# Locality-hashed attention with two mixture-of-experts layers: the hash bits of K and Q computed together, in two row tiles of the array

## The chip, the cores and the metric

The kernel runs on one core of one Trainium2 chip. The metric is device time in microseconds (us) of one execution. All arithmetic of the reference is done in the one launch.

## The reference, cut to what matters

Three stages follow one another: attention over hashed buckets, a mixture of experts with one expert per token, and one with two experts per token. Only the attention is touched by the change:

```python
# q, k, v: (2, 8, 768, 64) float32; proj: (64, 6)
q_bits = (np.einsum('bhsd,dk->bhsk', q, proj) > 0).astype(np.int64)
k_bits = (np.einsum('bhsd,dk->bhsk', k, proj) > 0).astype(np.int64)
q_bucket = np.sum(q_bits * 2 ** np.arange(6), axis=-1)      # 64 buckets
k_bucket = np.sum(k_bits * 2 ** np.arange(6), axis=-1)
mask = q_bucket[:, :, :, None] == k_bucket[:, :, None, :]
scores = np.where(mask, np.matmul(q, k.transpose(0, 1, 3, 2)) / 8, -1e9)
attn = softmax(scores)                                       # (2, 8, 768, 768)
out = np.matmul(attn, v)
```

The attention output, 1536 tokens of 512 values, goes through `_moe_ref` and then `_moe2_ref`, each with 8 experts of 512 x 1024 x 512.

## The kernel before

**Pairs and steps.** The 16 heads are worked in 8 pairs (`PAIRS`, index n). A pair has 12 steps (`STEPS = 2 * QC`, index s; QC is 6): each is 128 queries of one head against all 768 keys. Within step s of pair n TensorE issues, in `main(n)` (L1153 on): the scores of step s + 2 (`score`, L1106: 4 matmuls, two over 512 keys and two over the other 256), the 6 transposes of the probabilities of step s (`transpose_probs`, L1115), and the products with V of the half pair before (`times_v`, L1129), 2 matmuls a step, each recorded as two passes, 4 matmuls in steps 1 and 7, none in steps 0 and 6. In steps 1 and 7 the result of a half pair is turned back into rows of tokens (`back`, L1142). So the step that starts with a score is followed by transposes and, mostly, by V.

**The other engines.** In each step ScalarE moves four transposed blocks from PSUM (`evac_ta`, L495), takes the exponentials of step s + 2 (`exp_block`, L488), and does one extra item: `q_high` (L474) in steps 2 and 3, `q_again` (L479) in 4 and 5, `evac_o` (L500) at the head of steps 0 and 6. `evac_o` copies the finished V product of a half pair from bank OB to SBUF and raises `o_ev`. VectorE takes the minimum of the scores (`max_block`, L743 and L747), copies two transposed blocks (`evac_tb`, L753), and prepares the next pair (`prepare`, L779 on): `k_high` (L716) in step 2, `k_low` (L720) in steps 3 and 5, `bit_rows` (L735) in steps 4 and 6, `q_low` (L726) in 8 and 9. In steps 1 and 7 it also runs `weigh` (L758 to L769).

**The hash bits.** `bits(n, j)` (L1096) is called for the next pair in step 3 (K, j = 0) and step 5 (Q, j = 1), between the scores and the transposes. It projects 1536 rows of 64 values as 3 matmuls of 64 x 32 against 64 x 512. Each takes one third t of the rows and writes 32 partitions, so the three lie in three column tiles of the array; as float32 each is carried out in two passes, which gives 6 recorded matmuls. The operands lie in partitions 0 to 63, though the inputs are stored twice, in partitions 0 to 63 and 64 to 127. Both K and Q write PSUM bank XB, which `back` also uses; `back` in step 7 therefore waits for both masks. (Only for the first pair K writes OB.) `bit_rows` then turns 76 partitions x 512 signs into the additive mask rows in SBUF and raises `mask_done`.

**Getting the bits into the operands.** `place_bits` (L240), on SyncE's queue, waits for `mask_done` and issues three DMAs for K and three for Q, which raise `bits_in`. The first score of the next pair, issued in step 10, waits for all six (`operands_ready`). Behind them on SyncE's queue stand the load of V and, after the last `q_low`, the loads of K and Q two pairs on.

**The first pair** has more to do in its steps: VectorE normalises the expert embedding in step 1 (`norm_emb`), TensorE transposes it into bank OB in step 4 (L1173), and VectorE copies it out in step 6 (`back_weights`, L806 to L812). TensorE waits for that (`emb_T`) at the end of step 6, because OB then takes the V products.

**Order.** Each engine's order is written out by hand; there is no planner. Semaphores carry all dependencies.

Of the kernel before, what the change touches and what calls it, by code (L numbers as in the profile page):

```python
# [15 lines left out]
def attention_moe_kernel(nc, qT, kT, v, proj, expert_emb, tau, m1_w1, m1_w2,  # L16
# [4 lines left out]
    B, H, S, D = v.shape  # L21
    BITS = proj.shape[1]
# [3 lines left out]
    QC = S // P  # L26
# [30 lines left out]
    with ctx:  # L57
# [213 lines left out]
        @block.sync  # L271
        def _(sp):
            def load_rows(n):
                b, hp, i = n // HP, n % HP, n % 2
                for name, src, landed in (("K", kT, k_in), ("Q", qT, q_in)):
                    sp.dma_start(rows_in[name][i][:], src[b, hp]).then_inc(landed[i], 16)

            def load_v(n):
                b, hp = n // HP, n % HP
                sp.dma_start(vv[n % 2][:].rearrange("p h c d -> p h (c d)"),  # L280
                             v_src[b, :, 2 * hp:2 * hp + 2, :]).then_inc(v_in[n % 2], 16)

            sp.dma_start(proj_raw[0:D, :], proj).then_inc(c_proj, 16)
            load_rows(0)
            place_bits(sp, 0, 0)
            place_bits(sp, 0, 1, (2,))
            sp.wait_ge(bits_in, 96)
            load_rows(1)
            load_v(0)
            load_v(1)  # L290
            sp.dma_start(tau_sb[:], tau.rearrange("(o a) -> o a", o=1).partition_broadcast(P)).then_inc(c_tau, 16)
            for i, w in enumerate((w_gate, w_noise)):
                sp.dma_start(gate_w[:, :, i * NX:(i + 1) * NX], w.rearrange("(k p) e -> p k e", p=P)).then_inc(c_in, 16)
            sp.dma_start(noise_sb[:].rearrange("p (b c) e -> p b (c e)", b=B),
                         noise.rearrange("(b p c) e -> p b (c e)", b=B, p=P)).then_inc(c_in, 16)

            def load_chunk(w1, w2, e, E, c):

                G = NCH * E + c
                if G >= RING:  # L300
                    sp.wait_ge(split_hi, G - RING + 1)
                    sp.wait_ge(split_lo, G - RING + 1)
                sp.dma_start(raw_slot(c), chunk_src(w1, w2, e, c)).then_inc(raw_in[c % RING], 16)

            for c in range(RING):
                load_chunk(m1_w1, m1_w2, 0, 0, c)

            def load_x2():
                sp.wait_ge(routed, 1)
                rests = rest_before(sp, 0, NX)  # L310
                for h in range(MTS[0]):
                    sp.wait_ge(LS[0][f"ym_out{h}"], 16 * NX)
                sp.wait_ge(LS[0]["yr_out"], 16 * (rests + 1))
                for t in range(NT):
                    b, c = t // QC, t % QC
                    sp.dma_start(x_sb[:, t, :], x2_dram[b * S:(b + 1) * S, :].rearrange("(p c) n -> p c n", p=P)[:, c, :])                        .then_inc(x2_in[t], 16)

            for n in range(PAIRS):
                if n:
                    place_bits(sp, n, 0)  # L320
                    place_bits(sp, n, 1)
                if n >= 2:
                    sp.wait_ge(pv_ps, 2 * (n - 1))
                    load_v(n)
                if n + 2 < PAIRS:
                    sp.wait_ge(lo_done, 4 * (n + 1))
                    sp.wait_ge(q2_done, 2 * (n + 1))
                    load_rows(n + 2)
            for E in range(2 * NX):
                for c in range(RING if E == 0 else 0, NCH):  # L330
                    if E == NX + 1 and c == RING:
                        load_x2()
                    load_chunk((m1_w1, m2_w1)[E // NX], (m1_w2, m2_w2)[E // NX], E % NX, E, c)
# [337 lines left out]
        def _(dve):  # L671
# [27 lines left out]
            def bit_operands():  # L699
                dve.wait_ge(k_ready, 1)  # L700
                link(v_.tensor_scalar(lane_low[:], lane_i[:], 31, None, ALU.bitwise_and))
                link(v_.tensor_copy(lane_f[:], lane_low[:]))
                link(v_.tensor_scalar(bit_floor[:, 0:1], lane_f[:], BITS - 0.5, -TINY, ALU.is_gt, ALU.mult))
                link(v_.tensor_scalar(bit_floor[:, 1:2], lane_f[:], BITS - 0.5, -TINY, ALU.is_lt, ALU.mult))
                dve.wait_ge(c_proj, 16)
                for j in range(2):
                    for i in range(2):
                        v_.tensor_scalar(proj_two[0:D, j, i * BITS:(i + 1) * BITS], proj_raw[0:D, :],
                                         1.0 if i != j else -1.0, None, ALU.mult).then_inc(proj_done, 1)

            bit_operands()
# [16 lines left out]

            def bit_rows(n, j):

                name, bank, top = "KQ"[j], XB if n or not j else OB, 2 * 32 + UP
                dve.wait_ge(bits_ps, 2 * n + j + 1)
                if n:
                    dve.wait_ge(bits_in, 96 * n)
                v_.tensor_scalar(row_bits[name][0:top, :], ps[0:top, bank, :], bit_floor[0:top, 1 - j:2 - j],  # L735
                                 MASK if j else 1.0, ALU.is_gt, ALU.mult).then_inc(mask_done, 1)
# [42 lines left out]
            def prepare(n, s):  # L779
                if s == 2:  # L780
                    k_high(n, 0)
                    k_high(n, 1)
                elif s in (3, 5):
                    k_low(n, s // 2 - 1)
                elif s in (4, 6):
                    bit_rows(n, s // 2 - 2)
                elif s in (8, 9):
                    q_low(n, s - 8)

# [24 lines left out]
            def main(n):  # L814
                for s in range(STEPS):
                    if s + 2 < STEPS:
                        max_block(n, s + 2)
                    elif n + 1 < PAIRS:
                        max_block(n + 1, s + 2 - STEPS)
                    evac_tb(n, s)  # L820
                    if n + 1 < PAIRS:
                        prepare(n + 1, s)
                    if n and s % QC == 1:
                        weigh(n - 1, s // QC)
                    if n == PAIRS - 1 and s in LOW_AT:
                        first_low(LOW_AT.index(s))
                    if n == 0 and s == 1:
                        norm_emb()
                    if n == 0 and s == 6:
                        back_weights()  # L830
                    if n == 0 and s == 9:
                        split_gate()
                    if n == 0 and s == 10:
                        token_parts()
# [247 lines left out]
        def _(pe):  # L1082
# [1 line left out]
            pe.wait_ge(k_ready, 1)  # L1084
            pe.wait_ge(proj_done, 4)

            def bits(n, j):

                name, bank, i = "KQ"[j], XB if n or not j else OB, n % 2
                pe.wait_ge((k_in, q_in)[j][i], 16 * (n // 2 + 1))  # L1090
                if n:
                    pe.wait_ge(mask_done, 2 * n + j)
                if n >= 2:
                    pe.wait_ge(x_part, 4 * (n - 2) + 2)
                for t in range(3):
                    last = te.matmul(ps[32 * t:32 * (t + 1), bank, :], proj_two[0:D, j, :],  # L1096
                                     rows_in[name][i][0:D, t * GW:(t + 1) * GW], start=True, stop=True)
                last.then_inc(bits_ps, 1)

            def score(n, s):  # L1100
                cq, head, b = s // 2, s % 2, n % 2
# [16 lines left out]
            def times_v(n, hf, kc):  # L1118
                b = n % 2
                if kc == 0:  # L1120
                    blocks = STEPS * n + (hf + 1) * 2 * HALF
                    pe.wait_ge(pta_ev, blocks + 1)
                    pe.wait_ge(ptb_ev, blocks + 1)
                    if n or hf:
                        pe.wait_ge(o_ev, 2 * n + hf)
                    if hf == 0:
                        pe.wait_ge(v_in[b], 16 * (n // 2 + 1))
                for head in range(2):
                    last = te.matmul(ps[head * D:(head + 1) * D, OB, 0:HALF * P], vv[b][:, head, kc, :],  # L1129
                                     probsT[hf][:, kc, head, :], start=(kc == 0), stop=(kc == QC - 1))  # L1130
# [22 lines left out]
            def main(n):  # L1153
                for s in range(STEPS):
                    if s + 2 < STEPS:
                        score(n, s + 2)
                    elif n + 1 < PAIRS:
                        operands_ready(n + 1, s + 2 - STEPS)
                        score(n + 1, s + 2 - STEPS)
                    if n + 1 < PAIRS and s in (3, 5):  # L1160
                        bits(n + 1, s // 2 - 1)
                    transpose_probs(n, s)
                    if n and s % QC == 1:
                        back(n - 1, s // QC)
                    for kc in PV_AT.get(s % QC, ()):
# [4 lines left out]
                    if n == 0 and s == 4:  # L1170
# [2 lines left out]
                            last = te.transpose(ps[:, OB, kk * NX:(kk + 1) * NX], emb[:, kk * P:(kk + 1) * P],  # L1173
                                                ident[0:NX, 0:NX])
                        last.then_inc(emb_ps, 1)
                    if n == 0 and s == 6:
                        pe.wait_ge(emb_T, 2)

            for j in range(2):
                bits(0, j)  # L1180
            for s in range(2):
                operands_ready(0, s)
                score(0, s)
# [205 lines left out]
```

## Time and profile before

| What | us |
|---|---|
| median of 3 runs | 863.29 |
| lowest and highest of them | 862.42, 864.1 |
| the profiled execution's own time | 863.07 |
| its span, first to last instruction | 861.3 |
| TensorE busy, share of the span | 789.0, 92% |
| VectorE busy | 502.4, 58% |
| ScalarE busy | 413.2, 48% |
| GpSimd busy | 241.3, 28% |

The profile is one execution on one core. Busy times count an engine's own work, not its waits, and matmuls overlap in the array, so a busy TensorE need not be at its peak. A timeline row gives the start, the time from the first start to the last end of a run of like instructions, the engine, the line, what is written from what, the shapes and the count; in square brackets stands the idle time before it and what ended that. The attention takes about the first third of the span.

### The profile page before, as it was taken

The page shows a single profiled execution, that of the slowest core. Times are in us where ns is not written, and L with a number is a line of the kernel's source. Part 1 is how long each engine was busy: PE and PEld are TensorE (multiplying, and loading weights), DVE is VectorE, ACT ScalarE, POOL GpSimd, SP SyncE. Part 2 cuts the span into 40 slices and gives each one's busy share as a digit, 9 for nine tenths or more (in the row PEclk, how much of TensorE's full clock was granted, in tenths as well). Part 3 has the DMA queues.
Part 4 walks back from the last instruction along what each step waited for, and adds up shares of the span by engine and source line. Part 5 has one row for each costly group of instructions (what it writes and reads, how often), then busy time and mean ns, then how long its engine had stood idle before and what let it go on. Part 6 is the DMA issues. An engine that isn't in the chain of part 4 may idle for free.

```text
span 861.3 us, 13754 instructions
## 1 busy us (share of the span) xinstructions
PE 789.0 (92%) x5200; PEld 623.6 (72%) x5200; DVE 502.4 (58%) x868; ACT 413.2 (48%) x681; POOL 241.3 (28%) x234
## 2 busy tenths in 40 slices
PE   4899999999999489999999863999999999999996
PEld 2566666666665378888888743879798998889795
DVE  4777777778777776666666356716163653446121
ACT  4667767768778454544444150515152442425110
POOL 2000000000000143334442101737363554637241
PEclk9899999999999699999999985999999999999999
DMA  4522521140002486666665531736353654446110
GB/s 167 204 75 67 182 96 47 56 169 27 4 23 68 152 273 220 209 217 224 210 214 191 195 119 40 235 107 198 113 178 130 236 174 159 129 180 184 39 40 37
DMA packets 48455, 120.35 MB, mean 140 GB/s; under 512 B 9586, under 2 KB 11656, under 8 KB 48112
## 3 DMA queue, kind: packets, MB, share of 16 engines
q1 hardware_dynamic: 35488, 87.21, 30.6%
q0 software_dynamic: 10432, 25.48, 9.0%
q10 hardware_dynamic: 2448, 6.46, 2.0%
q8 instruction: 60, 0.98, 0.5%
q14 instruction: 27, 0.22, 0.1%
HBM read 104.09 MB, written 16.61 MB: 140 GB/s over the span
## 4 chain that ended last, share of the span: by engine, by line
PE 85%; DVE 6%; DMA 3%; ACT 2%; issue 2%; POOL 1%; ACTq 0%; SPq 0%; POOLq 0%; DVEq 0%
PE ps L1280 25%; PE ps L1298 24%; PE ps L1106 9%; PE ps L1129 8%; PE ps L1115 7%; PE ps L1096 2%; PE ps L1268 2%; PE ps L1326 2%; PE ps L1342 2%; PE ps L1142 2%; DMA raw<-in_moe_w 1%; DVE row_low L743 1%; PE ps L1225 1%; DVE oh_lo L927 1%; PE ps L1193 1%
## 5 line engine op out<-in xcount | busy, mean ns | idle before, releaser
L608 ACT ACTIVATE w_hi<-raw 128x1024 fp32r<-128x1024 f32 x120 | 125.2, 1055 | 99.1 <-PE ps L1280 64.5
L966 DVE TENSOR_TENSOR w_lo<-raw,w_hi 128x1024 fp32r<-128x1024 f32 x120 | 145.6, 1226 | 42.1 <-ACT w_hi L608 41.6
L1298 PE MATMUL ps<-xTm_hi,w_hi 128*128 128x224 f32 (+1 forms) x512 | 156.9, 306 | 5.5 <-ACT xTm_hi L600 3.1
L1298 PE MATMUL ps<-xTm_hi,w_lo 128*128 128x224 f32 (+1 forms) x512 | 155.8, 304 | 0.0
L1298 PE MATMUL ps<-xTm_lo,w_hi 128*128 128x224 f32 (+1 forms) x512 | 155.8, 304 | 0.0
L376 POOL DMA_INDIRECT xm<-x_tokens,ids x40 | 41.6, 1041 | 347.7 <-DVE ids L932 328.4
L1280 PE MATMUL ps<-w_hi,hT_hi 128*128 128x512 f32 (+1 forms) x320 | 128.6, 402 | 3.0 <-DVE hT_lo L976 3.0
L1280 PE MATMUL ps<-w_hi,hT_lo 128*128 128x512 f32 (+1 forms) x320 | 125.5, 392 | 0.0
L1280 PE MATMUL ps<-w_lo,hT_hi 128*128 128x512 f32 (+1 forms) x320 | 125.1, 391 | 0.0
L743 DVE TENSOR_REDUCE row_low<-ps 128x1 f32<-128x768 f32 x96 | 91.7, 955 | 45.1 <-PE ps L1106 44.4
L1106 PEld LDWEIGHTS ps<-K,Q 128*128 128x128 f32 (+1 forms) x384 | 67.7, 197 | 63.8 <-issue 34.1
L488 ACT ACTIVATE probs<-ps,exp_in 128x768 f32<-128x768 f32 x96 | 95.2, 992 | 23.6 <-DVE exp_in L747 23.4
L1298 PEld LDWEIGHTS ps<-xTm_hi,w_hi 128*128 128x128 f32 x512 | 97.1, 190 | 10.0 <-issue 5.8
L1106 PE MATMUL ps<-K,Q 128*128 128x512 f32 (+3 forms) x384 | 96.7, 375 | 7.9 <-DMA Q<-row_bits_Q 4.0
L1298 PEld LDWEIGHTS ps<-xTm_lo,w_hi 128*128 128x128 f32 x512 | 97.2, 190 | 0.1
L1298 PEld LDWEIGHTS ps<-xTm_hi,w_lo 128*128 128x128 f32 x512 | 97.2, 190 | 0.0
L1115 PE MATMUL ps<-ident,probs 128*128 128x128 f32 x576 | 82.0, 279 | 1.2 <-ACT probsT L495 0.9
L495 ACT ACTIVATE probsT<-ps 128x512 f32<-128x512 f32 x96 | 57.0, 594 | 52.4 <-PE ps L1115 51.7
L619 ACT ACTIVATE hT_hi<-ps 128x384 fp32r<-128x384 f32 (+1 forms) x96 | 48.6, 507 | 65.4 <-PE ps L1298 65.4
L1129 PE MATMUL ps<-probsT,v 128*64 128x384 f32 x384 | 79.9, 513 | 0.0
L1115 PEld LDWEIGHTS ps<-ident,probs 128*128 128x128 f32 x576 | 65.7, 142 | 16.9 <-issue 16.4
L1280 PEld LDWEIGHTS ps<-w_hi,hT_hi 128*128 128x128 f32 (+1 forms) x320 | 58.5, 183 | 16.4 <-DVE hT_lo L976 4.0
(218 smaller groups left out, 978.1 us busy)
## 6 DMA issues: line engine op xcount, KB each, us to landing
raw<-in_moe_w SPq DMA_DIRECT2D x128, 512.0 KB, 4.7
rows_K<-in_k SPq DMA_DIRECT2D x8, 768.0 KB, 4.3
rows_Q<-in_q SPq DMA_DIRECT2D x8, 768.0 KB, 5.7
v<-in_v SPq DMA_DIRECT2D x8, 384.0 KB, 3.3
out<-zero_row ACTq DMA_DIRECT2D x1, 3072.0 KB, 14.4
x_tokens<-x_sb ACTq DMA_DIRECT2D x2, 1536.0 KB, 6.0
x_sb<-x_tokens SPq DMA_DIRECT2D x12, 256.0 KB, 5.3
xm<-x_tokens,ids POOLq DMA_INDIRECT x40, 3.5
```

The costliest lines, as they stand in the source:

```text
L376: return g.indirect_dma_start(out=dst, out_offset=None, in_=rows, in_offset=bass.IndirectOffsetOnAxis(ap=idx, axis=0), bounds_check=rows.s ...
L488: a.activation(probs[s % 2][:], ps[:, sc:sc + 2, :].rearrange("p a n -> p (a n)")[:, 0:S], ACT.Exp, bias=exp_in[:, s % 2, 1:2], scale=exp_ ...
L495: a.activation(probsT[hf][:, 0:NA, head, cq * P:(cq + 1) * P], ps[:, PTA, 0:NA * P].rearrange("p (c n) -> p c n", n=P), ACT.Copy).then_inc ...
L608: a.activation(w_hi[E % 2][:, c, :], raw[:, c % RING, :], ACT.Copy).then_inc(split_hi, 1)
L619: a.activation(hT_hi[:, FC * i:FC * (i + 1), 0:TW], ps[:, n % UP_BANKS, 0:FC * TW].rearrange("p (k n) -> p k n", n=TW), ACT.Relu).then_inc ...
L743: v_.tensor_reduce(lows[:, 1:2], ps[:, sc:sc + 2, :].rearrange("p a n -> p (a n)")[:, 0:S], AX.X, ALU.min)\
L966: v_.tensor_tensor(w_lo[E % 2][:, c, :], raw[:, c % RING, :], w_hi[E % 2][:, c, :].bitcast(f32), ALU.subtract).then_inc(split_lo, 1)
L1106: last = te.matmul(ps[:, bank, 0:hi - lo], opd[a_][b][0:rows, head, cq * P:(cq + 1) * P], opd[b_][b][0:rows, head, lo:hi], start=(i == 0), ...
L1115: last = te.transpose(ps[:, bank, i * P:(i + 1) * P], probs[s % 2][:, kc * P:(kc + 1) * P], ident[:])
L1129: last = te.matmul(ps[head * D:(head + 1) * D, OB, 0:HALF * P], vv[b][:, head, kc, :], probsT[hf][:, kc, head, :], start=(kc == 0), stop=( ...
L1280: last = te.matmul(ps[0:rows, bank, :], x_[:, fc, h * P:h * P + rows], w_[par][:, c, w], start=(fc == 0 and i == 0), stop=(fc == KF - 1 an ...
L1298: last = te.matmul(ps[:, n % UP_BANKS, j * TW:(j + 1) * TW], w_[par][:, kk, f], x_[:, kk, 0:TW], start=(kk == 0 and m == 0), stop=(kk == K ...
```

## The change

`bits` is called once for the next pair, in step 6 after the transposes, and issues the six matmuls of K and Q alternately. Q's projection operands move to partitions 64 to 127, so that K and Q lie in different row tiles of the array, and Q writes bank OB instead of XB. The waits follow: the bits now wait for both inputs, for the masks of the pair before, for `x_part` as before and, from the third pair's bits on, for `o_ev` of the V product that leaves OB in the same step; for the second pair they wait for `emb_T`. The first V product of a pair waits for both masks. VectorE makes both masks in step 6 instead of one each in 4 and 6, and `back_weights` moves from step 6 to step 5. The projection is loaded twice, into both halves of the partitions.

```diff
-            sp.dma_start(proj_raw[0:D, :], proj).then_inc(c_proj, 16)
+            for half in range(2):
+                sp.dma_start(proj_raw[half * D:(half + 1) * D, :], proj).then_inc(c_proj, 16)
...
-                dve.wait_ge(c_proj, 16)
+                dve.wait_ge(c_proj, 32)
                 for j in range(2):
+                    rows = slice(j * D, (j + 1) * D)
                     for i in range(2):
-                        v_.tensor_scalar(proj_two[0:D, j, i * BITS:(i + 1) * BITS], proj_raw[0:D, :],
+                        v_.tensor_scalar(proj_two[rows, j, i * BITS:(i + 1) * BITS], proj_raw[rows, :],
                                          1.0 if i != j else -1.0, None, ALU.mult).then_inc(proj_done, 1)
...
             def bit_rows(n, j):
-                name, bank, top = "KQ"[j], XB if n or not j else OB, 2 * 32 + UP
+                name, bank, top = "KQ"[j], (XB, OB)[j], 2 * 32 + UP
...
-                elif s in (4, 6):
-                    bit_rows(n, s // 2 - 2)
+                elif s == QC:
+                    bit_rows(n, 0)
+                    bit_rows(n, 1)
...
-                    if n == 0 and s == 6:
+                    if n == 0 and s == 5:
                         back_weights()
...
-            def bits(n, j):
-
-                name, bank, i = "KQ"[j], XB if n or not j else OB, n % 2
-                pe.wait_ge((k_in, q_in)[j][i], 16 * (n // 2 + 1))
-                if n:
-                    pe.wait_ge(mask_done, 2 * n + j)
+            def bit_tile(n, j, t):
+                rows = slice(j * D, (j + 1) * D)
+                return te.matmul(ps[32 * t:32 * (t + 1), (XB, OB)[j], :], proj_two[rows, j, :],
+                                 rows_in["KQ"[j]][n % 2][rows, t * GW:(t + 1) * GW], start=True, stop=True)
+
+            def bits(n):
+
+                for j in range(2):
+                    pe.wait_ge((k_in, q_in)[j][n % 2], 16 * (n // 2 + 1))
+                pe.wait_ge(mask_done, 2 * n)
                 if n >= 2:
                     pe.wait_ge(x_part, 4 * (n - 2) + 2)
+                    pe.wait_ge(o_ev, 2 * (n - 1))
+                else:
+                    pe.wait_ge(emb_T, 2)
                 for t in range(3):
-                    last = te.matmul(ps[32 * t:32 * (t + 1), bank, :], proj_two[0:D, j, :],
-                                     rows_in[name][i][0:D, t * GW:(t + 1) * GW], start=True, stop=True)
-                last.then_inc(bits_ps, 1)
+                    last = [bit_tile(n, j, t) for j in range(2)]
+                last[0].then_inc(bits_ps, 1)
+                last[1].then_inc(bits_ps, 1)
...
                     if hf == 0:
                         pe.wait_ge(v_in[b], 16 * (n // 2 + 1))
+                        if n + 1 < PAIRS:
+                            pe.wait_ge(mask_done, 2 * (n + 2))
...
-                    if n + 1 < PAIRS and s in (3, 5):
-                        bits(n + 1, s // 2 - 1)
                     transpose_probs(n, s)
+                    if n + 1 < PAIRS and s == QC:
+                        bits(n + 1)
...
-                    if n == 0 and s == 6:
-                        pe.wait_ge(emb_T, 2)
 
             for j in range(2):
-                bits(0, j)
+                pe.wait_ge((k_in, q_in)[j][0], 16)
+                for t in range(3):
+                    first = bit_tile(0, j, t)
+                first.then_inc(bits_ps, 1)
```

## Rows read from the trace of the kernel before

**Rows 1.** The page, chain that ended last: share of the span by engine

```profile
PE 85%; DVE 6%; DMA 3%; ACT 2%; issue 2%; POOL 1%; ACTq 0%; SPq 0%; POOLq 0%; DVEq 0%
```

**Rows 2.** Timeline of TensorE, pair 3 from step 3 to step 8

```profile
127.14 0.97 PE L1106 MATMUL ps<-K,Q 128*128 128x512 f32 x4
128.04 1.06 PE L1096 MATMUL ps<-rows_K,proj_two 64*32 64x512 f32 x6
129.03 0.88 PE L1115 MATMUL ps<-ident,probs 128*128 128x128 f32 x6
...
130.63 0.97 PE L1106 MATMUL ps<-K,Q 128*128 128x512 f32 x4
...
132.98 0.98 PE L1106 MATMUL ps<-K,Q 128*128 128x512 f32 x4
...
136.48 0.98 PE L1106 MATMUL ps<-K,Q 128*128 128x512 f32 x4
137.30 0.82 PE L1115 MATMUL ps<-ident,probs 128*128 128x128 f32 x6
137.87 0.94 PE L1106 MATMUL ps<-K,Q 128*128 128x512 f32 x4
138.87 0.85 PE L1115 MATMUL ps<-ident,probs 128*128 128x128 f32 x6
139.79 0.97 PE L1142 MATMUL ps<-back_w,o_sb 128*128 128x144 f32 x6
...
142.13 0.97 PE L1106 MATMUL ps<-K,Q 128*128 128x512 f32 x4
```

**Rows 3.** Line L1096: durations in ns (min/median/max), starts, shapes

```profile
L1096 PE MATMUL ps<-rows_K,proj_two x48: 589/613/1057, 7.6 to 224.8; 64*32 64x512 f32 x48
```

**Rows 4.** Timeline of ScalarE, pair 3, steps 4 to 6

```profile
132.83 0.99 ACT L488 ACTIVATE probs<-ps,exp_in 128x768 f32<-128x768 f32 x1 [0.15 <-DVE exp_in L747]
...
136.06 0.99 ACT L488 ACTIVATE probs<-ps,exp_in 128x768 f32<-128x768 f32 x1
...
137.03 0.83 ACT L479 ACTIVATE Q<-rows_Q 64x768 fp32r<-64x768 f32 x1
137.76 0.47 ACT L500 ACTIVATE o_sb<-ps 128x384 f32<-128x384 f32 x1
```

**Rows 5.** Timeline of VectorE, pair 3, steps 5 to 7

```profile
136.13 0.94 DVE L720 TENSOR_TENSOR K<-rows_K,K 64x768 fp32r<-64x768 f32 x1
137.50 0.96 DVE L743 TENSOR_REDUCE row_low<-ps 128x1 f32<-128x768 f32 x1 [0.43 <-PE ps L1106]
...
138.91 0.74 DVE L735 TENSOR_SCALAR row_bits_Q<-ps,bit_floor 76x512 f32<-76x512 f32 x1
139.56 0.94 DVE L743 TENSOR_REDUCE row_low<-ps 128x1 f32<-128x768 f32 x1
```

**Rows 6.** Timeline of SyncE's DMA queue, pair 3: the issues that place Q's bits

```profile
139.67 2.23 SPq L240 DMA_DIRECT2D Q<-row_bits_Q  x3
```

**Rows 7.** Chain of waits, start of the kernel: start, us, what

```profile
13.01 2.25 DMA Q<-row_bits_Q
```

**Rows 8.** The page, DMA issues: count, size, median us to landing

```profile
rows_Q<-in_q SPq DMA_DIRECT2D x8, 768.0 KB, 5.7
```

**Rows 9.** Timeline of TensorE, pair 0, steps 5 to 8

```profile
33.45 1.92 PE L1096 MATMUL ps<-rows_Q,proj_two 64*32 64x512 f32 x6 [1.14 <-DVE row_bits_K L735]
...
41.58 0.98 PE L1106 MATMUL ps<-K,Q 128*128 128x512 f32 x4 [2.17 <-DVE back_w L812]
...
43.15 2.73 PE L1129 MATMUL ps<-probsT,v 128*64 128x384 f32 x8
45.81 1.37 PE L1106 MATMUL ps<-K,Q 128*128 128x512 f32 x4
```

**Rows 10.** Timeline of VectorE, pair 0: the first copy of back_weights

```profile
40.44 0.41 DVE L806 COPY back_w<-ident 128x512 f32<-128x512 f32 x1
```

**Rows 11.** Busy us by engine, granted clock, DMA share, GB/s, pair 0

```profile
core 0: us, PE busy (x) PEld busy (x) DVE busy (x) ACT busy (x) POOL busy (x), PEclk, DMA share, GB/s
33.00:36.00 3.00, 2.55 (x9) 0.92 (x10) 1.33 (x3) 1.17 (x3) 0.00 (x0) 0.51 0.12 37
```

## The prediction

> **What bounds the kernel now.** I read the chain that ended last first: 85% of it is TensorE [rows 1], so what TensorE does or waits for in the attention moves the end, provided that what follows is tied to it. It is: the experts need the routed tokens, and the weight buffers are freed by splits issued in the last pair. I take a gain in the attention as passed on whole.
>
> Then TensorE's timeline over steps 3 to 8 of pair 3 [rows 2], one of seven pairs that prepare the next. A step without bits takes 2.35 us (130.63 to 132.98), one with bits 3.49 and 3.50 (127.14 to 130.63, 132.98 to 136.48). So a group of bits costs 1.14 us on the engine that sets the pace, twice a pair. Next the line of the bits [rows 3]: a pass takes 0.61 us, yet six take 1.06 from first start to last end [rows 2], so the three column tiles already run side by side. Last, ScalarE, VectorE and SyncE around step 6 [rows 4 to 6], since the new place has new waits, and the first pair [rows 9 to 11], which differs.
>
> **The change, in a middle pair.** Clock: 0 at the scores of step 3 (127.14). Before, the scores of step 8 start at 142.13, that is 14.99.
>
> 1. *Steps 3 to 5 without bits.* Three steps of 2.36: the scores of step 6 start at 7.08 instead of 9.34. This needs the others to hold the pace. VectorE from its minimum to its third item takes 1.41 (137.50 to 138.91) and `k_low` 0.94 [rows 5], in sum 2.35 plus some 0.03 for the hand-over: just enough. ScalarE from an exponential to `q_again` takes 0.97, from there to its next item 0.73 (137.03 to 137.76) [rows 4], and by the same rates its copy some 0.55: about 2.25, so enough.
>
> 2. *The wait for the V product's bank.* TensorE could issue the bits 0.82 + 0.57 after 7.08 (scores to transposes to the next item, 136.48, 137.30, 137.87) [rows 2], at 8.47. But `evac_o` stands behind `q_again` on ScalarE. The exponential of a step starts 2.20 after its scores (130.63 to 132.83) [rows 2, 4], so in step 5 at 4.72 + 2.20 = 6.92; `q_again` follows 0.97 later, `evac_o` 0.73 later at 8.62, done 0.47 later at 9.09. With 0.11 to reach TensorE the bits start at 9.20: a new idle time of 0.73 us, with the whole of TensorE's queue behind it.
>
> 3. *The bits.* Twelve passes where there were six. No row shows two row tiles at once. Bounds: the advance of one group, 0.99 (128.04 to 129.03), if they overlap entirely, and 1.98 if not at all; less is excluded, as K's three matmuls alone take the first. I take 0.99, since the only concurrency shown is of disjoint tiles [rows 2, 3] and the issue alternates between the new ones. The scores of step 7 start at 10.19. The Trainium skill, TensorEngine Tiling (Array Packing), § Key Properties, states that different tiles can execute weight loads and matmuls in parallel; by it the value is the one taken, and no row here shows it for row tiles.
>
> 4. *The masks.* Both K and Q finish 1.06 after 9.20, at 10.26. VectorE makes K's mask from 10.29, Q's 0.65 later (138.91 to 139.56), done 0.74 after that at 11.68 [rows 5]. `back` waits for both: 11.68 + 0.14 = 11.82. TensorE meanwhile does scores (0.82) and transposes (at most 0.92 to `back`, which includes a wait) [rows 2] and is ready at 11.93 at the latest. So the two masks are covered, with nothing to spare; if the bits or VectorE come later, every microsecond is paid. The new wait of the first V product asks for the same masks behind `back`, so it costs nothing here. The row first: one mask is 0.74 against a full step of TensorE work of 2.35. The Trainium skill, same page, § PSUM Bottleneck, warns that tiling speeds up TensorE but not the evacuation of PSUM. By it the masks would be exposed; by the rows they are just hidden. What exposure would cost is a rival below.
>
> 5. *To step 8.* From `back` to the next scores 2.34 (139.79 to 142.13) [rows 2]: 11.82 + 2.34 = 14.16, against 14.99. **Gain 0.83 a pair**, six pairs (1 to 6): 5.0 us. Of the 1.14 saved by one group gone, 0.73 goes to the new wait and about 0.4 comes back from step 7, where TensorE had lost 0.18 before the transposes (1.00 instead of 0.82) and some 0.25 before `back`.
>
> 6. *The bits' DMAs.* All six now queue on SyncE from 11.03 (K's mask): twice 2.23 [rows 6] puts the last issue's start near 14.8, and landing 2.25 later [rows 7] at 17.0. The scores of step 10 need them at 14.16 + 2 x 2.36 = 18.9. Hidden by 1.9 us. Loads of V and of later rows stand behind them and are needed a pair or more later: nothing.
>
> **The first pair.** K's bits in step 3 stood before a wait for ScalarE, so removing them gains nothing there. Q's bits were held 1.14 us, until K's mask was done, and start at 33.45; from the same time the granted clock is 0.51 [rows 11] of 2.4 GHz, about the lower level of 1.2, and six passes take 1.92 instead of 1.06 [rows 9]. TensorE then waits 2.17 for `back_weights`, and the scores of step 8 start at 45.81, with the V products at 2.73 for eight passes.
>
> New: VectorE is free when it would have begun K's mask, 33.45 - 0.14 - 0.74 = 32.57. Its minimum and copies 1.41, `k_low` 0.94 [rows 5], `back_weights` 1.14 to TensorE's release (40.44 to 41.58) [rows 9, 10]: the bits start at 32.57 + 3.49 = 36.06. Then step 7: 0.99 for the bits, 0.82 and about 0.8 for scores and transposes (the masks, 2.6 after the bits' start as above, end together with these), and about 1.45 for V (2.34 less 0.90 for `back`): 40.1 at the full clock. Gain up to 5.7 us. If the clock is low for the whole stretch, each TensorE item costs about 1.8 times as much (1.92 for 1.06): 4.06 becomes 7.3, and transposes and scores ahead of the bits add about 0.6 to it, in sum 44.0, gain 1.8. Before, the clock fell while TensorE waited for K's mask; the new stretch has its own waits and still less work, so I expect a fall, but fewer items meet it. I take 3.6, between the two.
>
> **The start** has one DMA issue more ahead of the K and Q loads, and Q's first bits may overlap K's. VectorE makes Q's mask only after `k_low`, when those bits were done anyway: 0, between -0.1 and +0.5.
>
> **Sum.** 5.0 + 3.6 = 8.6 us. 863.07 (the profiled execution's own time) - 8.6 = 854.5; it lay 0.22 below the median of 863.29, so I forecast 854.7. Bounds of the terms: middle pairs 4.0 to 5.5, first pair 1.8 to 5.7, start -0.1 to 0.5: 851.9 to 858.0.
>
> **Rivals.**
> A. *The row tiles do not overlap.* The bits take 1.98 on the path; the pair goes from 14.16 to 15.15, 0.16 worse than before, over six pairs 1.0; the first pair keeps 2.6. Net 1.6: 861.7. For: no row shows such overlap. Against: column tiles do overlap. 0.10; half an overlap lands near 858.
> B. *ScalarE or VectorE cannot hold 2.36 a step,* so the bank is released late. If ScalarE's items cost their full durations, 0.99 + 0.83 + 0.6 + 0.19 = 2.6 a step, `evac_o` is 1.0 late by step 6 and the bits wait 1.7: six pairs lose 1.0 each, total gain 2.6: 860.7. Against: back-to-back items start 0.97 and 0.73 apart [rows 4]. 0.09.
> C. *The masks are exposed,* the page's case: VectorE enters step 6 late or the masks wait for each other outside TensorE's cover. At 1.4 a pair (both masks) over seven pairs 9.8 goes: 864.5, slower by 0.14%, so the same. Against: step 4's above [rows 5]. 0.04.
> D. *Slower: the bits arrive late.* Place: the scores of step 10, waiting for the last DMA. It decides once landing takes over 4.1 us from the start of the last issue. Loads of 768 KB land in 5.7 [rows 8]; at that each of seven pairs waits 1.6 longer, 11.2 in all: 865.9. For: six DMAs in one burst, V's load right behind. Against: 2.25 shown at the start [rows 7], and the DMA engines are nearly idle in this stretch of a pair. 0.06.
>
> **Numbers.** Forecast 0.71, A 0.10, B 0.09, C 0.04, D 0.06. A difference of 0.2% (1.7 us) is about what can be told from no change. Faster by more than that: the forecast, B, and half of A, 0.85; the same 0.09; slower 0.06. The range takes in the bounds of the forecast, partial overlap and B.
>
> **What would show it.** In a middle pair: steps 3, 4, 5 at 2.36; the bits twelve passes in about 1.06, after an idle time of about 0.7 released by `evac_o` (L500); `back` right behind the transposes; 14.16 from the scores of step 3 to those of step 8 instead of 14.99. The row bits' DMAs in one burst, with no wait at step 10. In pair 0 one wait, for `back_weights`, and step 8 near 42. Wrong if the twelve passes take about 2 us, if steps 3 to 5 exceed 2.4, if step 10 waits on a DMA, or if the time gained in the attention is missing at the end.

## The result and the profile after

The changed kernel takes 855.3 us in the median of 6 runs (852.46 to 856.62), beside 863.69 us for the kernel before (6 runs on the same chip); the ratio is 0.9903, with a 95% interval of 0.9886 to 0.9921. The interval lies clear of 1: the kernel is faster, by 1.0%. The forecast was 854.7 us in a range of 851.5 to 861.0. The profiled execution took 855.14 us, with a span of 853.3.

Here is a middle pair of the kernel after, from the scores of step 3 (121.72) to those of step 8 (136.01), the same stretch as [rows 2]. The rows are from its timeline, all engines together. The twelve passes of the bits are recorded singly; of the first six and of the last six, the first and the last stand here. Weight loads are left out.

```profile
121.72 0.97 PE L1116 MATMUL ps<-K,Q 128*128 128x512 f32 x4
...
124.07 0.98 PE L1116 MATMUL ps<-K,Q 128*128 128x512 f32 x4
...
126.43 0.98 PE L1116 MATMUL ps<-K,Q 128*128 128x512 f32 x4
...
128.80 0.98 PE L1116 MATMUL ps<-K,Q 128*128 128x512 f32 x4
...
129.62 0.82 PE L1125 MATMUL ps<-ident,probs 128*128 128x128 f32 x6
129.63 0.83 ACT L480 ACTIVATE Q<-rows_Q 64x768 fp32r<-64x768 f32 x1
...
130.36 0.47 ACT L501 ACTIVATE o_sb<-ps 128x384 f32<-128x384 f32 x1
...
130.98 0.59 PE L1092 MATMUL ps<-rows_K,proj_two 64*32 64x512 f32 x1 [0.54 <-ACT o_sb L501]
...
131.01 0.61 PE L1092 MATMUL ps<-rows_Q,proj_two 64*32 64x512 f32 x1
...
131.41 0.59 PE L1092 MATMUL ps<-rows_K,proj_two 64*32 64x512 f32 x1
...
131.47 0.59 PE L1092 MATMUL ps<-rows_Q,proj_two 64*32 64x512 f32 x1
...
131.99 0.98 PE L1116 MATMUL ps<-K,Q 128*128 128x512 f32 x4
...
132.11 0.75 DVE L737 TENSOR_SCALAR row_bits_K<-ps,bit_floor 76x512 f32<-76x512 f32 x1 [0.81 <-PE ps L1092]
...
132.78 0.74 DVE L737 TENSOR_SCALAR row_bits_Q<-ps,bit_floor 76x512 f32<-76x512 f32 x1
132.81 0.82 PE L1125 MATMUL ps<-ident,probs 128*128 128x128 f32 x6
132.89 2.28 SPq L240 DMA_DIRECT2D K<-row_bits_K  x3
...
133.66 0.97 PE L1154 MATMUL ps<-back_w,o_sb 128*128 128x144 f32 x6
...
135.21 2.23 SPq L240 DMA_DIRECT2D Q<-row_bits_Q  x3
...
136.01 0.97 PE L1116 MATMUL ps<-K,Q 128*128 128x512 f32 x4
```

Read it from the top. The steps without bits are 2.35, 2.36 and 2.37 us long. The twelve passes start in two groups of six, the first within 0.03 us and the second within 0.06, and the next scores start 1.01 us after the first pass: one group of six took 0.99 before [rows 2]. Ahead of them TensorE stands idle for 0.54 us, until `evac_o` on ScalarE (130.36, behind `q_again`) has emptied bank OB. `back` starts 0.14 us after Q's mask ends (132.78 + 0.74 = 133.52). The whole stretch is 14.29 us instead of 14.99.

The list of TensorE's waits up to 290 us (us in total, times, longest) has the new one, six times, and no wait for a DMA but that of the first scores. Its lines for these, with that for the projection at the start of the kernel:

```profile
PE ps L1092 <- DVE proj_two L710: 7.8, 1, 7.8
...
PE ps L1116 <- DMA Q<-row_bits_Q: 4.9, 1, 4.9
PE ps L1092 <- ACT o_sb L501: 3.2, 6, 0.5
```

The first pair of the kernel after, TensorE's timeline, beside [rows 9]:

```profile
28.48 0.44 PE L1125 MATMUL ps<-ident,probs 128*128 128x128 f32 x2 [1.07 <-DVE probsT L755]
29.26 0.98 PE L1116 MATMUL ps<-K,Q 128*128 128x512 f32 x4 [0.34 <-ACT probs L489]
30.57 1.51 PE L1125 MATMUL ps<-ident,probs 128*128 128x128 f32 x6 [0.33 <-ACT probsT L496]
...
32.53 1.65 PE L1116 MATMUL ps<-K,Q 128*128 128x512 f32 x4
...
37.94 0.59 PE L1092 MATMUL ps<-rows_K,proj_two 64*32 64x512 f32 x1 [0.20 <-DVE back_w L815]
...
42.21 0.98 PE L1116 MATMUL ps<-K,Q 128*128 128x512 f32 x4
```

VectorE waits for the scores that start at 32.53:

```profile
34.22 0.96 DVE L745 TENSOR_REDUCE row_low<-ps 128x1 f32<-128x768 f32 x1 [1.21 <-PE ps L1116]
```

Busy time by engine, with the granted clock (the figure behind the five busy times, ahead of the DMA share and GB/s) in three stretches of it:

```profile
28.00:33.00 5.00, 3.84 (x17) 2.98 (x18) 4.93 (x11) 4.84 (x9) 0.00 (x0) 0.75 1.00 417
33.00:36.00 3.00, 3.00 (x12) 2.71 (x12) 1.63 (x5) 2.45 (x5) 0.00 (x0) 0.50 0.06 23
36.00:41.00 5.00, 4.61 (x33) 3.13 (x34) 4.83 (x11) 3.65 (x7) 0.00 (x0) 0.87 0.02 5
```

The wait of 2.17 us for `back_weights` is down to 0.20. The transposes at 30.57 already take 1.51 us instead of about 0.8, and the scores at 32.53 take 1.65 instead of 0.98; from 33 to 36 us the granted clock is 0.50, the lower of the two levels (1.2 of 2.4 GHz). So it has fallen earlier than in the kernel before, where the first slow item starts at 33.45. It is back when the bits start at 37.94, whose passes take 0.59 us. Step 8 begins at 42.21 instead of 45.81.

**Where the 8 us came from**, in the two profiled executions, in us. The ends of the stretches are TensorE's: first scores 15.30 and 15.41; step 8 of pair 0 at 45.81 and 42.21; step 8 of pair 6 at 238.41 and 230.18; start of the last `back` at 282.25 and 274.00; end of the span.

| Stretch | before | after | gain |
|---|---|---|---|
| to the first scores | 15.30 | 15.41 | -0.11 |
| first pair, to step 8 | 30.51 | 26.80 | 3.71 |
| six middle pairs | 192.60 | 187.97 | 4.63 |
| last pair | 43.84 | 43.82 | 0.02 |
| both expert layers | 579.05 | 579.3 | -0.25 |

A middle pair is 31.96 us before (scores of step 8 at 142.13 and 174.09) and 31.26 after. Six times 0.70 is 4.2; the remaining 0.4 of the third line is the last of the low clock in the kernel before, whose step 8 of pair 0 takes 2.75 us instead of 2.36.

### The profile page after: what moved, and what is told of

Its sections match the earlier page's. It is cut to its first block, busy times and chain, and to the rows that moved or that the text cites. A ratio compares the mean times of both kernels' runs of the same rounds, so it can differ in the third digit from the quotient of the medians.

```text
span 853.3 us, 13755 instructions
## 1 busy us (share of the span) xinstructions
PE 780.9 (92%) x5200; PEld 624.5 (73%) x5200; DVE 502.1 (59%) x868; ACT 413.4 (48%) x681; POOL 240.4 (28%) x234
## 4 chain that ended last, share of the span: by engine, by line
PE 82%; DVE 7%; ACT 4%; DMA 3%; issue 2%; POOL 1%; SPq 1%; POOLq 0%; DVEq 0%; ACTq 0%
PE ps L1293 26%; PE ps L1311 25%; PE ps L1116 9%; PE ps L1141 7%; PE ps L1125 6%; PE ps L1281 2%; PE ps L1339 2%; PE ps L1355 2%; PE ps L1154 2%; DVE row_low L745 2%; DMA raw<-in_moe_w 1%; ACT probs L489 1%; PE ps L1092 1%; DMA x_sb<-x_tokens 1%; DVE oh_lo L930 1%
```

## The experiments

Times are medians on a chip that also ran the kernel before. There were three chips: one for experiments 1 to 4, where the kernel before took 863.95 us, one for 5 to 7 and the first version of 9 (864.57 us), one for 8 and the other two of 9 (863.73 us). The changed kernel's 855.3 us stand beside 863.69, and the four medians of the kernel before lie within 0.9 us. Medians from different chips are compared with that in mind. "End of the attention" is the start of the last `back` in the profiled execution: 282.25 in the kernel before, 274.00 in the changed one.

**1. One row tile.**

```diff
             def bit_tile(n, j, t):
-                rows = slice(j * D, (j + 1) * D)
+                rows = slice(0, D)
...
-                    rows = slice(j * D, (j + 1) * D)
+                    rows = slice(0, D)
                     for i in range(2):
```

> The changed kernel, but with Q's projection operands and rows read from partitions 0 to 63, as K's are: one row tile, everything else (one place, two banks, alternate issue) kept. Theory (the row tiles overlap, and the bits lie on the path): the twelve passes take 1.98 us to the next scores instead of 1.0, each of the seven pairs that make bits gets 0.9 to 1.0 us longer, in sum 6.3 to 7.0, so about 862, hardly below the kernel before. Rival (the passes overlap in any case, because what limits is the columns' streams): within 1 us of the changed kernel, about 855.

Measured: 860.69 us (12 runs), ratio 0.9958 to the kernel before, interval 0.9937 to 0.9979. TensorE's timeline in a middle pair:

```profile
68.70 1.07 PE L1092 MATMUL ps<-rows_K,proj_two 64*32 64x512 f32 x6 [0.54 <-ACT o_sb L501]
69.55 1.07 PE L1092 MATMUL ps<-rows_Q,proj_two 64*32 64x512 f32 x6
70.55 0.98 PE L1116 MATMUL ps<-K,Q 128*128 128x512 f32 x4
```

Q's passes now start 0.85 us after K's, and the scores 1.85 us after the first, not 1.01. The two banks and the alternate order are kept here, so the overlap is that of the row tiles, and it is on the path. The six middle pairs of this kernel take 192.96 us, against 192.60 before and 187.97 with row tiles: moving the bits to one place gains nothing there by itself. What this kernel still gains over the one before, 3.0 us at the end of the attention (279.21), lies in the first pair. My number for it, 862, was 1.3 too high, since I counted 0.9 to 1.0 in each of seven pairs. It is 0.83 in each of the six middle pairs (192.96 less 187.97, over six), and only 0.22 in the first, whose step 8 starts at 42.43.

**2. ScalarE empties the bank sooner.**

```diff
-                        if s in (4, 5):
-                            q_again(n + 1, s - 4)
+                        if s in (4, 6):
+                            q_again(n + 1, s // 2 - 2)
```

> The changed kernel, with ScalarE's second q_again moved from step 5 to step 6, behind the exponential, so that evac_o is 0.73 us earlier. Theory (the new wait of the bits for evac_o, 0.54 us of idle a pair, is on the path): the wait goes, a middle pair gets 0.5 to 0.7 us shorter, six pairs 3 to 4 us, so about 851.5. Rival (the masks on VectorE set when back may start, whatever the bits wait for, or ScalarE becomes the bound in step 6): less than 1 us gained, about 855.

Measured: 852.12 us (6 runs), ratio 0.986, interval 0.9828 to 0.9893. TensorE:

```profile
67.03 0.82 PE L1125 MATMUL ps<-ident,probs 128*128 128x128 f32 x6
67.77 0.61 PE L1092 MATMUL ps<-rows_K,proj_two 64*32 64x512 f32 x1
```

and ScalarE, whose `evac_o` now follows the exponential of step 5:

```profile
67.03 0.48 ACT L501 ACTIVATE o_sb<-ps 128x384 f32<-128x384 f32 x1
```

The bits follow the transposes by 0.74 us without a wait, and a middle pair takes 30.70 us (step 8 at 42.12 and 72.82), 0.57 less. The attention ends at 270.41, 3.6 us sooner; the medians differ by 3.2. So the wait that the change brought was on the path, and the masks behind it move along.

**3. Not alternated.**

```diff
-                for t in range(3):
-                    last = [bit_tile(n, j, t) for j in range(2)]
-                last[0].then_inc(bits_ps, 1)
-                last[1].then_inc(bits_ps, 1)
+                for j in range(2):
+                    for t in range(3):
+                        last = bit_tile(n, j, t)
+                    last.then_inc(bits_ps, 1)
```

> The changed kernel, with the six matmuls of the bits issued as K, K, K, Q, Q, Q instead of alternately; row tiles and banks kept. Theory (the array starts a matmul as soon as its own tile is free, and weights are fetched ahead): the same 1.0 us to the next scores, the time within 0.5 us of the changed kernel. Rival (the alternate order is what makes the two row tiles overlap, the first passes of Q otherwise wait for the second passes of K): the bits take 1.4 to 1.9 us, 3 to 6 us in sum, so 858 to 861.

Measured: 856.4 us (6 runs), ratio 0.9909, interval 0.9875 to 0.9943, which holds the changed kernel's 0.9903.

```profile
68.48 0.63 PE L1092 MATMUL ps<-rows_K,proj_two 64*32 64x512 f32 x3 [0.54 <-ACT o_sb L501]
68.50 0.63 PE L1092 MATMUL ps<-rows_Q,proj_two 64*32 64x512 f32 x3
68.91 0.63 PE L1092 MATMUL ps<-rows_K,proj_two 64*32 64x512 f32 x3
68.95 0.61 PE L1092 MATMUL ps<-rows_Q,proj_two 64*32 64x512 f32 x3
69.49 0.98 PE L1116 MATMUL ps<-K,Q 128*128 128x512 f32 x4
```

The same 1.01 us to the scores, and the attention ends at 273.83. The alternate order has no part in the gain.

**4. The kernel before with back_weights a step earlier.**

```diff
-                    if n == 0 and s == 6:
+                    if n == 0 and s == 5:
                         back_weights()
```

> The kernel before, with back_weights in step 5 of the first pair instead of step 6, and nothing else of the change. Theory (much of the first pair's 3.6 to 4 us came from the wait of 2.17 us that back_weights caused): 1 to 2 us faster than the kernel before, about 862. Rival (the first pair's gain is that of the bits' place and of the clock alone): no difference, 863.5.

Measured: 861.99 us (12 runs, 858.28 to 862.7), ratio 0.9967, interval 0.9947 to 0.9987: 2.0 us faster. The profiled execution was the fastest of them, with the attention ending at 276.98, and its windows say why:

```profile
28.00:33.00 5.00, 3.50 (x21) 2.50 (x20) 4.93 (x10) 4.97 (x9) 0.00 (x0) 1.00 0.96 399
33.00:36.00 3.00, 2.67 (x19) 1.75 (x20) 1.98 (x5) 2.03 (x5) 0.00 (x0) 1.00 0.11 31
```

The clock did not fall. Up to 33 us this kernel does what the one before does, with the same stalls, so whether the clock falls in the first pair differs between executions. Step 8 starts at 40.90, and 0.98 us of the wait for `back_weights` is left. The edit is worth about 2 us of the median; one profile of each can't separate it from the clock.

**5. Filling the first pair's waits.**

```diff
+            def keep_warm(k):
+                for _ in range(k):
+                    te.transpose(ps[:, XB, 0:P], ident[:], ident[:])
+
             def transpose_probs(n, s):
+                if n == 0 and s == 4:
+                    keep_warm(3)
...
+                    if n == 0 and s == 3 and bank == PTB:
+                        keep_warm(8)
                     pe.wait_ge(free, STEPS * n + s + 1)
...
                     transpose_probs(n, s)
+                    if n == 0 and s == 3:
+                        keep_warm(3)
```

> The changed kernel, with 14 more transposes of the identity into the free bank XB, in the waits of steps 3 and 4 of the first pair only (8 before the last two transposes of step 3, 3 after them, 3 in step 4). Theory (the first pair runs at the lower clock because TensorE idles about 1.1 + 0.3 + 0.3 us there, and the low clock is what keeps its gain below the 5.7 us of the full clock): the granted clock stays at 1.00 from 28 to 41 us, the scores of step 8 of pair 0 start near 40.3 instead of 42.2, total about 853.5. Rival (VectorE and ScalarE pace the first pair anyway, or the clock falls in spite of the filling): step 8 near 42, 855.

Measured: 853.21 us (6 runs, 850.69 to 856.57), ratio 0.9876, interval 0.9843 to 0.9909. The granted clock stayed up:

```profile
33.00:36.00 3.00, 2.46 (x16) 1.96 (x16) 2.93 (x7) 3.00 (x6) 0.00 (x0) 1.00 0.06 23
```

Step 8 starts at 40.91, 1.3 us sooner, not the 1.9 expected. Part of the difference, 0.2 us, is not theirs: the scores of 29.26 start at 29.48 here, and do so too in experiment 9 without these transposes. For the rest, VectorE and ScalarE, busy for 2.93 and 3.00 of these 3 us, set the pace. The intervals of this kernel and of the changed one overlap, and they ran on different chips, so a gain in the median (2.1) is not shown.

**6. Twelve DMAs for the bits.**

```diff
-                eng.dma_start(flat(opd[name + "2"][n % 2])[D:D + UP, t * GW:(t + 1) * GW].bitcast(f32),
-                              row_bits[name][32 * t:32 * t + UP, :]).then_inc(bits_in, 16)
+                for r in (0, BITS):
+                    eng.dma_start(flat(opd[name + "2"][n % 2])[D + r:D + r + BITS, t * GW:(t + 1) * GW].bitcast(f32),
+                                  row_bits[name][32 * t + r:32 * t + r + BITS, :]).then_inc(bits_in, 16)
```

(the counts waited for are doubled everywhere)

> The changed kernel, with each third of the mask rows placed by two DMAs of 6 rows instead of one of 12, so twelve issues a pair where there were six. Measures the slack before step 10, rival D of the prediction. Theory (each issue takes 0.74 us on SyncE whatever its size, landing 2.25 us after the last issue's start, slack 1.8 us): the last issue starts 4.5 us later, the scores of step 10 wait for the DMA 2.5 to 3 us in each of seven pairs, in sum 18 to 20, about 875. Rival (placing the bits has several us more slack than I worked out): less than 5 us, below 860.

Measured: 885.85 us (6 runs), ratio 1.0259, interval 1.0217 to 1.0301. SyncE's queue and the scores of step 10, pair 2:

```profile
118.71 4.17 SPq L241 DMA_DIRECT2D Q<-row_bits_Q  x6
...
124.22 1.48 PE L1117 MATMUL ps<-K,Q 128*128 128x512 f32 x4 [1.86 <-DMA Q<-row_bits_Q]
```

Six issues of 12 KB take 4.17 us, 0.70 each, hardly less than those of 24 KB (2.23 for three, 0.74 each). The last starts 3.9 us later relative to K's first than in the changed kernel, and TensorE waits 1.86: the changed kernel's slack is about 2.0 us there, as worked out (1.9). In the first pair TensorE waits 2.75, so the slack there is only about 1.1. The seven waits are 1.84 to 4.03 us, 17.2 in sum; the longest stands in the pair in which a store of 3 MB is issued while the bits are on their way. The time rose by 30.5, not 20. The last `back` starts at 300.69, 26.7 us later than in the changed kernel. Of that, 17.2 are the waits, and 2.3 lie ahead of the first scores (17.68 instead of 15.41). The other 7 us go with the lower clock, which followed four of the waits: those four pairs are 1.6 to 2.3 us longer than in the changed kernel plus their wait, the other three 0.05 to 0.08. After two of the four, the scores themselves took 1.48 and 1.55 us instead of 0.98. In the profiled executions the remaining 3.6 us lie behind the attention, and I did not trace them.

**7. A longer mask.**

```diff
+                if n and j == 0:
+                    v_.tensor_scalar(twin[0:top, :], ps[0:top, bank, :], bit_floor[0:top, 1 - j:2 - j],
+                                     1.0, ALU.is_gt, ALU.mult)
                 v_.tensor_scalar(row_bits[name][0:top, :], ps[0:top, bank, :], bit_floor[0:top, 1 - j:2 - j],
```

> The changed kernel, with K's mask made twice in step 6 (once more, into a scratch tile), so that both masks are done 0.65 us later. Theory (the masks just reach the time at which back could start, so each microsecond more is paid): 0.65 us in each of six middle pairs and the first, in sum 4 to 4.6, about 859.5. Rival (back has slack behind the transposes, and the masks are still covered): less than 1.5 us, below 857.

Measured: 859.9 us (12 runs), ratio 0.9951, interval 0.9932 to 0.997. The scratch tile `twin` is 128 x 512. The wait in its list:

```profile
PE ps L1158 <- DVE row_bits_Q L741: 4.2, 6, 0.7
```

Six times 0.7 us: a middle pair takes 31.94 us (step 8 at 42.47 and 74.41) instead of 31.27, so the whole of the added mask is paid. The masks have no slack; experiment 8 shows that they are already late by a little.

**8. back waits for K's mask alone.**

```diff
-                    pe.wait_ge(mask_done, 2 * (n + 3))
+                    pe.wait_ge(mask_done, 2 * (n + 3) - 1)
```

> The changed kernel, with back in step 7 waiting for K's mask alone instead of both; the first V product behind it still waits for both. Theory (in a middle pair TensorE is ready for back 0.17 us before Q's mask is done, all that the masks cost now): back follows the transposes by 0.68 us instead of 0.85, 0.17 us a pair, 1 us in sum, 854.3. Rival (the V product takes over the wait): the pair stays at 31.26 us, no difference.

Measured: 853.45 us (5 runs), ratio 0.9882, interval 0.9862 to 0.9902.

```profile
70.29 0.82 PE L1125 MATMUL ps<-ident,probs 128*128 128x128 f32 x6
70.95 0.90 PE L1154 MATMUL ps<-back_w,o_sb 128*128 128x144 f32 x6
71.78 1.51 PE L1141 MATMUL ps<-probsT,v 128*64 128x384 f32 x8
```

`back` follows the transposes by 0.66 us instead of 0.85, and the V product follows `back` by 0.83 instead of 0.90 or 0.91. A middle pair is 31.00 us (step 8 at 42.22 and 73.22), 0.26 less. The attention ends at 272.42, 1.6 us sooner, somewhat more than expected; the V product does not inherit the wait.

**9. Together.** Edits 2, 5 and 8. In the texts put in here, e2 is experiment 2, e6 is experiment 5, and the best version is this one:

> The changed kernel with three edits together: q_again one step later (as in e2), the filling transposes of the first pair (as in e6), and back waiting for K's mask alone, as only K's bits lie in the bank it writes; the first V product still waits for both. Theory: e2's 3.2 us; 0.15 to 0.2 us a middle pair from the weaker wait, 1 us in sum; up to 2 us from the clock of the first pair: 849 to 850. Rival (VectorE's second mask now meets the V product, or the filling brings nothing): 852, as e2.

Measured: 849.83 us (6 runs, 848.38 to 854.07), ratio 0.9831, interval 0.9799 to 0.9863. Then edits 2 and 8 without the filling:

> The changed kernel with q_again one step later and back waiting for K's mask alone: the best version of the last call without its filling transposes. Theory: e2's 852.1 less 0.2 us a middle pair, 851; the rest of the 2.3 us between e2 and the best version is the clock of the first pair. Rival (the filling does nothing for the median): the same time as the best version, run beside it here.

Measured: 850.98 us (5 runs), ratio 0.9861, interval 0.9836 to 0.9886. And beside it the full version again:

> The best version of the last call once more, beside the one without its filling transposes, on the same chip. Theory (the filling keeps the granted clock of the first pair at 1.00): 1.3 us faster than the one without. Rival: no difference.

Measured: 848.9 us (5 runs), ratio 0.9834, interval 0.9814 to 0.9854. Edits 2 and 8 add up: a middle pair takes 30.38 us (step 8 at 40.90 and 71.28), against 31.27 less 0.57 and 0.26. The filling does not stand out in these two profiled executions: the clock stood at 1.00 in the first pair with it and without it. This is the version without:

```profile
33.00:36.00 3.00, 2.46 (x16) 1.95 (x16) 2.93 (x7) 3.00 (x6) 0.00 (x0) 1.00 0.08 33
```

Both attentions end alike, at 267.30 and 267.31. So the first pair does not account for the 2.1 us between the medians in these profiles. All the profiles together say more. Without filling, the changed kernel and its variants were profiled in eight executions, and the granted clock from 33 to 36 us was 0.50 in seven of them (the changed kernel and experiments 1, 2, 3, 6, 7 and 8), 1.00 only in the eighth, this one. With filling it was 1.00 in all three. That makes it likely that the filling keeps the clock up, on few profiles and of kernels that differ. Leaving out experiment 6, step 8 of pair 0 starts at 42.12 to 42.47 where the clock fell and at 40.70 to 40.91 where it did not, 1.2 to 1.8 us sooner. The best version is about 6 us below the changed kernel (855.3, on another chip) and 15 below the kernel before.

## Why the prediction held, and where it did not

- **What bounds** the attention: TensorE, with what it waits for. The attention shrank by 8.25 us and the span by 8.0.
- **Steps 3 to 5** at 2.36: they are, at 2.35 to 2.37. VectorE and ScalarE hold that pace (rival B falls).
- **The wait for the bank**: start of the bits forecast at 9.20 after step 3's scores (121.72), measured 9.26 (130.98). I called it 0.73 us of idle, counted from the earliest possible issue; the profile puts 0.54 down as idle. Experiment 2 shows its price, 0.57 a pair.
- **The bits**: 0.99 forecast, 1.01 measured. The row tiles overlap wholly (rival A falls, experiment 1). What I quoted for it from the Trainium skill, TensorEngine Tiling (Array Packing), § Key Properties, that tiles run in parallel, holds here: twelve passes in the time of six.
- **The masks**: forecast 11.68, measured 11.80 (133.52); `back` forecast 11.82, measured 11.94. I judged them covered with nothing to spare. In fact TensorE was ready at 11.75 (transposes at 132.81, plus the 0.66 that experiment 8 shows to the next item), so 0.19 us was exposed, plus 0.07 more behind it. The warning of the same page of the Trainium skill, § PSUM Bottleneck, is thus borne out in small: the masks, which empty these banks, are what limits next, by 0.26 us a pair (experiment 8), not by the 1.4 of rival C.
- **Gain of a middle pair**: this is the term that was mis-sized: 0.83 forecast, 0.70 measured, 4.2 us over six instead of 5.0. The difference of 0.13 is made of small hand-overs that I took too short: 0.06 in the wait for the bank, 0.02 in the bits, 0.04 in the masks, 0.01 behind `back`. The prediction's remark that some 0.25 comes back ahead of `back` does not fit its own sum, which gives 0.11 (0.92 less 0.81); measured, it is 0.07 (0.92 less 0.85).
- **The bits' DMAs**: 1.9 us of slack forecast, 2.0 found by experiment 6 (rival D falls; it is real, but 2 us away in a middle pair and 1.1 in the first). I had called the DMA engines nearly idle in this stretch; from 139 to 146 us in the kernel before they are busy 27% of the time, which did no harm.
- **The first pair**: 3.6 forecast, 3.71 measured to step 8, and 0.4 more behind it. The sum agrees, but the way there does not. The removed bits of step 3 had been filling a wait: without them TensorE idles 1.07 us for VectorE (28.48), and the clock has fallen at 30.57 already; that the one brings the other is not shown. The step that failed is the start of the bits, 37.94 and not 36.06. I let VectorE set it, free at 32.57, but VectorE waits 1.21 us for scores that run at the lower clock, and starts its minimum at 34.22. By 37.94 the clock has risen, so the items behind run at the full one. My value was a point between two bounds, and the agreement is luck. How the 3.71 us divide between `back_weights`, the bits' place and the clock stays open: experiment 1 shows only that 3.4 of them (45.81 less 42.43) do not need the row tiles.
- **The start**: forecast 0, measured 0.11 later.
- **The bounds**: the lower ends of the terms add up to 852.0, not 851.9.

## What to carry to other kernels

Two groups of small matmuls, each contracting over 64 partitions, shared the array's time here when one read partitions 0 to 63 and the other 64 to 127: twelve passes took 1.01 us, against 1.85 with both on partitions 0 to 63. They wrote different banks; whether they would overlap into one bank was not tried. Of what this saved on TensorE, 0.57 us a pair went to the bank's release and 0.26 to the masks behind, until experiments 2 and 8 won it back. Before counting such a gain, follow each added wait to the engine that releases it and look at what is queued there: here moving one ScalarE item by a step was worth more than a third of the change (0.57 us a pair beside 0.70 in the middle pairs, 3.6 of 8.25 at the end of the attention). When two results leave in one step, let each consumer wait for its own.

## What was not expected of the hardware

- The order of issue did not matter for the overlap. Issued K, K, K, Q, Q, Q, all first passes still start within 0.02 us (68.48, 68.50), and the scores follow after the same 1.01 us.
- The granted clock of the first pair differs between executions with the same stalls: it fell to 0.51 in the kernel before, and stayed at 1.00 in experiment 4, which differs from it only after 33 us.
- The scores start slow in every profile here: those at 19.42 in the changed kernel take 1.65 us instead of 0.98, while the granted clock reads 1.00 from 15 to 25 us. When this ends differs as well: the scores at 24.11 take 0.95 there, but those at 24.56 still take 1.53 in the version with edits 2 and 8. Why stays open.
- The expert layers, which no kernel here changes, take from the last `back` to the end of the span 585.2 us in one profiled execution of the full version and 579.5 in the other, with the attention ending at 267.08 and 267.31. That scatter of several us is larger than most effects measured here, and what makes it stays open.
